# Channel stage in tiles of 512 and 256 tokens instead of 384, with u kept in blocks of 128 tokens

**Profile.** One profiled execution on the slowest core, in us unless ns is written; L12 is line 12 of the kernel. 1 busy time (PEld: TensorE's weight loads), 2 busy tenths in 40 slices (PEclk: granted clock), 3 DMA queues, 4 the chain that ended last, 5 costly groups with the idle time before them and its releaser, 6 DMA issues.

```text
span 787.9 us, 13313 instructions
## 1 busy us (share of the span) xinstructions
PE 773.1 (98%) x4938; PEld 679.3 (86%) x4938; DVE 309.4 (39%) x626; ACT 261.4 (33%) x660; POOL 208.3 (26%) x170
## 2 busy tenths in 40 slices
PE   8999999999999999999999999999999999999997
PEld 4555555579898989898988999999999999999997
DVE  4455556545554545555475303303212132121211
ACT  6777888853232332313114222201002011020110
POOL 0444455443444444433450098000000000000000
PEclk9999999999999999999999999999999999999999
DMA  7556665531000000000044000000000000000001
GB/s 223 156 176 195 186 181 181 167 91 48 0 0 0 0 0 0 0 0 0 0 160 161 1 1 1 1 1 40 0 40 0 0 40 0 40 0 0 40 0 40
DMA packets 26736, 42.72 MB, mean 54 GB/s; under 512 B 3664, under 2 KB 15696, under 8 KB 26704
## 3 DMA queue, kind: packets, MB, share of 16 engines
q1 hardware_dynamic: 26704, 42.29, 16.8%
HBM read 37.49 MB, written 4.79 MB: 54 GB/s over the span
## 4 chain that ended last, share of the span: by engine, by line
PE 84%; DMA 8%; issue 3%; ACT 2%; DVE 2%; SPq 1%; DVEq 0%; ACTq 0%
PE PS L351 76%; DMA SPREAD<-inverse 5%; DMA inverse<-PT 3%; PE PS L377 2%; PE PS L396 2%; ACT PT L851 1%; PE PS L424 1%; DVE NMAX L595 1%; ACT PR L826 1%; PE PS L528 1%; PE PS L410 1%; SPq L276 1%; PE PS L445 0%; PE PS L531 0%; DVE XU L799 0%
## 5 line engine op out<-in xcount | busy, mean ns | idle before, releaser
L946 ACT ACTIVATE HH<-PS 128x384 fp32r<-128x384 f32 x72 | 35.4, 492 | 239.1 <-PE PS L351 239.1
L351 PE MATMUL PS<-HH,C_LO 128*128 128x384 f32 x288 | 96.2, 334 | 0.0
L351 PE MATMUL PS<-UH,C_HI 128*128 128x384 f32 x288 | 96.2, 334 | 0.0
L351 PE MATMUL PS<-UL,C_HI 128*128 128x384 f32 x288 | 96.2, 334 | 0.0
L351 PE MATMUL PS<-UH,C_LO 128*128 128x384 f32 x288 | 96.2, 334 | 0.0
L351 PE MATMUL PS<-HH,C_HI 128*128 128x384 f32 x288 | 96.2, 334 | 0.0
L351 PE MATMUL PS<-HL,C_HI 128*128 128x384 f32 x288 | 96.2, 334 | 0.0
L791 DVE SCALAR_TENSOR_TENSOR HL<-PS,HH 128x384 fp32r<-128x384 f32 x72 | 40.1, 558 | 117.2 <-ACT HH L946 117.2
L595 DVE TENSOR_REDUCE NMAX<-PS 128x1 f32<-128x64 f32 (+2 forms) x144 | 63.5, 485 | 53.9 <-PE PS L377 53.2
L826 ACT ACTIVATE PR<-PS,NMAX 128x64 f32<-128x64 f32 (+2 forms) x144 | 75.1, 532 | 23.2 <-DVE NMAX L595 22.6
L396 PEld LDWEIGHTS PS<-IDF,PR 128*128 128x128 f32 x400 | 43.0, 140 | 35.4 <-ACT PR L826 21.9
(11 more groups left out here) (98 smaller groups left out, 1470.5 us busy)
## 6 DMA issues: line engine op xcount, KB each, us to landing
KR<-in_kT SPq DMA_DIRECT2D x15, 576.0 KB, 4.1
C_RAW<-in_w_c SPq DMA_DIRECT2D x2, 3072.0 KB, 10.6
QR<-in_qT SPq DMA_DIRECT2D x16, 320.0 KB, 3.6
SPREAD<-inverse SPq DMA_DIRECT2D x32, 144.0 KB, 3.1
VB<-in_v SPq DMA_DIRECT2D x16, 256.0 KB, 3.2
out<-XU SPq DMA_DIRECT2D x5, 768.0 KB, 3.3
WKR_RAW<-in_w_kr SPq DMA_DIRECT2D x8, 384.0 KB, 4.0
WV_RAW<-in_w_v SPq DMA_DIRECT2D x8, 256.0 KB, 4.4
```

The source lines that it names most:

```text
L351: last = nc.tensor.matmul(o, a, b, start=start and i == 0, stop=stop and i == n - 1)
L946: nc.scalar.activation(HH[:, f, :], PS[:, f % 3, 0:TILE], ACT.Relu).then_inc(h_hi, 1)
```

**Old kernel.**

| What | Value |
|---|---|
| median of three runs | 786.44 us |
| profiled execution: time | 789.7 us |
| profiled execution: span | 787.9 us |
| TensorE matmul busy | 773.1 us (98%) |
| TensorE weight load busy | 679.3 us (86%) |
| VectorE busy | 309.4 us (39%) |
| ScalarE busy | 261.4 us (33%) |
| six largest matmul groups (128x384, channel stage) | 96.2 us busy each, 334 ns mean, 288 each |

**Computes.**

```python
# 1. attention, causal in blocks of 64, 4 x 8 heads of 64
attn = softmax(where(block_i >= block_j, q @ k.T / 8, -1e9)) @ v
# 2. gated feed-forward, x_prev is x one token earlier
k = maximum((mu_k * x + (1 - mu_k) * x_prev) @ w_k, 0)        # 512 -> 1024
x = sigmoid((mu_r * x + (1 - mu_r) * x_prev) @ w_r) * (k * k @ w_v)
# 3. token stage, then channel stage
h = maximum(x.T @ w_tok1, 0) @ w_tok2                         # over the 576 tokens, 576 -> 256 -> 576
u = x + h.T
out = u + maximum(u @ w_ch1, 0) @ w_ch2                       # 512 -> 1536 -> 512
```

**Change tried.** The channel stage takes four tiles of 512 tokens in a loop and one of 256 behind it. u is laid out in blocks of 128 tokens, each with four feature groups of 128, so that a tile is four blocks, or two. HL is split over two places in memory. The token stage's regions become 256 and 320 tokens for the even batches, 320 and 256 for the odd ones, and a region of 320 is copied into u by two instructions. In the last tile the last three hidden groups are taken feature group by feature group, so that the four outputs come ready nine matmuls apart instead of three. The output tensor's layout in memory follows u.

```diff
-REGIONS = (((0, TILE), (TILE, S)), ((0, HT), (HT, S)))
+REGIONS = (((0, 4 * BLOCK), (4 * BLOCK, S)), ((0, 5 * BLOCK), (5 * BLOCK, S)))
+CT = 4 * P
+CTILES = -(-B * S // CT)
+CLAST = B * S - (CTILES - 1) * CT
...
+        def u_of(block, n):
+            return XU[:, bass.ds(block * D, n * D)]
+        def feature_of(block, n, d):
+            return u_of(block, n).rearrange("p (b c q) -> p c b q", b=n, c=CD)[:, d, :, :]
+        def low_h(f, n):
+            return HL_FRONT[:, f, 0:n] if f < NF2 - 2 else HL_BACK[:, f - NF2 + 2, 0:n]
...
-            with pe.Fori(0, TILES) as t:
+            def weighted(width, f, d):
+                ws = slice(f * D + d * P, f * D + d * P + P)
+                mm = three(PS[:, 4 + d, 0:width], [(C2_HI[:, ws], C2_LO[:, ws], HH[:, f, 0:width], low_h(f, width))],
+                           f == 0, f == NF2 - 1)
+                if f == NF2 - 1:
+                    mm.then_inc(y_ready, 1)
+            def channels(t, width):
+                blocks = width // P
                 pe.wait_ge(us_hi, t + 1)
                 pe.wait_ge(us_lo, t + 1)
                 for f in range(NF2):
...
-                    three(PS[:, f % 3, 0:TILE],
-                          [(C1_HI[:, fs[c]], C1_LO[:, fs[c]], UH[:, :, c, :], UL[:, :, c, :]) for c in range(CD)],
+                    three(PS[:, f % 3, 0:width],
+                          [(C1_HI[:, fs[c]], C1_LO[:, fs[c]], UH[:, 0:blocks, c, :], UL[:, 0:blocks, c, :]) for c in range(CD)],
                           True, True).then_inc(h_ready, 1)
...
-                for f in range(NF2):
+                tail = 3 if width == CLAST else 0
+                for f in range(NF2 - tail):
...
+                if tail:
+                    pe.wait_ge(h_hi, t * NF2 + NF2)
+                    pe.wait_ge(h_lo, t * NF2 + NF2 + H_FREE)
+                    for d in range(CD):
+                        for f in range(NF2 - tail, NF2):
+                            weighted(width, f, d)
+            with pe.Fori(0, CTILES - 1) as t:
+                channels(t, CT)
+            channels(CTILES - 1, CLAST)
...
+                first = 9 * g + 4 * e
                 for d in range(CD):
                     for r, (lo, hi) in enumerate(REGIONS[e]):
                         act.wait_ge(u_ready, 8 * batch + 2 * d + r + 1)
                         src = PS[:, turned_bank(batch, d, r), 0:hi - lo]
...
+                        at0 = lo + HALF if e else lo
+                        if hi - lo == 5 * BLOCK:
+                            half = slice(0, HALF) if e else slice(4 * BLOCK, 5 * BLOCK)
+                            nc.scalar.copy(u_of(first if e else first + 4, 1)[:, P * d + (HALF if e else 0):P * d + (P if e else HALF)],
+                                           src[:, half]).then_inc(u_done, 1)
+                            src, at0 = (src[:, BLOCK:5 * BLOCK], P) if e else (src[:, 0:4 * BLOCK], at0)
+                        nc.scalar.copy(feature_of(first + at0 // P, 2, d), src.rearrange("p (b q) -> p b q", q=P)).then_inc(u_done, 1)
```

More of the change, by code:

```diff
@@ L114, in program @@
         C2_HI = at("C2_HI", R + 118784, [NC2], F32R)
[L115 to L118, removed]
+        HH = at("HH", R + 24576, [NF2, CT], F32R)
+        HL_FRONT = at("HL_FRONT", R + 49152, [NF2 - 2, CT], F32R)
+        HL_BACK = at("HL_BACK", TOK + 16384, [2, CT], F32R)
+        UH = at("UH", TOK, [CT // P, CD, P], F32R)
+        UL = at("UL", TOK + 8192, [CT // P, CD, P], F32R)
         POFF = [P * (j // 2 + 1) * (j // 2) + P * (j // 2 + 1) * (j % 2) for j in range(NB)]
@@ L195, in xu @@
             return XU[:, bass.ds(tile * SLOT + offset, size)]
-        def halves_of(tile, d):
-            return xu(tile, 0, CD * TILE).rearrange("p (h c n) -> p c h n", h=2, c=CD)[:, d, :, :]
+        def u_of(block, n):
[4 more added lines that the diff above has]
+            return HL_FRONT[:, f, 0:n] if f < NF2 - 2 else HL_BACK[:, f - NF2 + 2, 0:n]
         def mix_bank(batch, m):
@@ L332, in _ @@
                          w_c2.rearrange("(c p) n -> p c n", p=P)).then_inc(c2_in, 16)
-            with sp.Fori(0, TILES - 1) as t:
+            with sp.Fori(0, CTILES - 1) as t:
                 sp.wait_ge(y_done, t * CD + CD + Y_FREE)
-                sp.dma_start(out[t], xu(t, 0, CD * TILE)).then_inc(out_done, 16)
+                sp.dma_start(out[:, bass.ds(t * 4 * D, 4 * D)], u_of(t * 4, 4)).then_inc(out_done, 16)
+            last = slice((CTILES - 1) * 4 * D, B * S // P * D)
             for d in range(CD):
[L337 to L340, removed]
+                sp.wait_ge(y_done, (CTILES - 1) * CD + d + 1 + Y_FREE)
+                sp.dma_start(out[:, last].rearrange("p (b c q) -> p c b q", c=CD, q=P)[:, d, :, :],
+                             feature_of((CTILES - 1) * 4, CLAST // P, d)).then_inc(out_done, 16)
+            sp.wait_ge(out_done, 16 * (CTILES - 1 + CD))
         @block.tensor
@@ L497, in tokens_in @@
                 if batch:
-                    pe.wait_ge(u_done, 8 * batch - 6 + U_FREE)
+                    pe.wait_ge(u_done, 12 * batch - 9 + U_FREE)
                 for m in range(MT):
@@ L516, in transposed_x @@
                 elif batch:
-                    pe.wait_ge(u_done, 8 * batch - 4 + 2 * d + U_FREE)
+                    pe.wait_ge(u_done, 12 * batch - 6 + 3 * d + U_FREE)
                 ds = slice(P * d, P * d + P)
@@ L567, in _ @@
                     if f in (0, 2):
-                        pe.wait_ge(u_done, 26 + 3 * f + U_FREE)
+                        pe.wait_ge(u_done, 39 + 9 * f // 2 + U_FREE)
                     pe.wait_ge(h_lo, t * NF2 + f - 2 + H_FREE)
                     fs = [slice(c * FF2 + f * P, c * FF2 + f * P + P) for c in range(CD)]
-                    three(PS[:, f % 3, 0:TILE],
-                          [(C1_HI[:, fs[c]], C1_LO[:, fs[c]], UH[:, :, c, :], UL[:, :, c, :]) for c in range(CD)],
+                    three(PS[:, f % 3, 0:width],
+                          [(C1_HI[:, fs[c]], C1_LO[:, fs[c]], UH[:, 0:blocks, c, :], UL[:, 0:blocks, c, :]) for c in range(CD)],
                           True, True).then_inc(h_ready, 1)
@@ L776, in _, with split_u, hidden, output @@
                     split_x(1, range(4, GCH))
-            def split_u(t):
+            def split_u(t, width):
                 if later(t):
                     dve.wait_ge(h_ready, t * NF2)
-                src = xu(t, 0, CD * TILE)
-                dst = [x[:, :, :, :].rearrange("p c h n -> p (c h n)") for x in (UH, UL)]
-                nc.vector.tensor_copy(dst[0], src).then_inc(us_hi, 1)
+                blocks = width // P
+                src = u_of(t * 4, blocks)
+                high, lower = (x[:, 0:blocks, :, :].rearrange("p b c q -> p (b c q)") for x in (UH, UL))
+                nc.vector.tensor_copy(high, src).then_inc(us_hi, 1)
                 dve.wait_ge(us_hi, t + 1)
-                nc.vector.tensor_tensor(dst[1], src, dst[0].bitcast(F32), ALU.subtract).then_inc(us_lo, 1)
-            def hidden(t):
+                nc.vector.tensor_tensor(lower, src, high.bitcast(F32), ALU.subtract).then_inc(us_lo, 1)
+            def hidden(t, width):
                 for f in range(NF2):
                     dve.wait_ge(h_hi, t * NF2 + f + 1)
-                    nc.vector.scalar_tensor_tensor(out=HL[:, f, :], in0=PS[:, f % 3, 0:TILE], scalar=0.0,
-                                                   in1=HH[:, f, :].bitcast(F32), op0=ALU.max, op1=ALU.subtract).then_inc(h_lo, 1)
-            def output(t):
+                    nc.vector.scalar_tensor_tensor(out=low_h(f, width), in0=PS[:, f % 3, 0:width], scalar=0.0,
+                                                   in1=HH[:, f, 0:width].bitcast(F32), op0=ALU.max, op1=ALU.subtract).then_inc(h_lo, 1)
+            def output(t, width):
                 dve.wait_ge(us_lo, t + 1)
@@ L797, in output @@
                     dve.wait_ge(y_ready, t * CD + d + 1)
-                    ys = halves_of(t, d)
-                    nc.vector.tensor_tensor(ys, PS[:, 4 + d, 0:TILE].rearrange("p (h n) -> p h n", h=2), ys,
+                    ys = feature_of(t * 4, width // P, d)
+                    nc.vector.tensor_tensor(ys, PS[:, 4 + d, 0:width].rearrange("p (b q) -> p b q", q=P), ys,
                                             ALU.add).then_inc(y_done, 1)
@@ L804, in _ @@
             dve.wait_ge(a_ready, 8)
[L805 to L813, removed]
+            dve.wait_ge(u_done, 24 + U_FREE)
+            split_u(0, CT)
+            dve.wait_ge(u_done, 48 + U_FREE)
+            with dve.Fori(0, CTILES - 2) as t:
+                hidden(t, CT)
+                split_u(t + 1, CT)
+                output(t, CT)
+            hidden(CTILES - 2, CT)
+            split_u(CTILES - 1, CLAST)
+            output(CTILES - 2, CT)
+            hidden(CTILES - 1, CLAST)
+            output(CTILES - 1, CLAST)
         @block.scalar
@@ L935, in _, with relus @@
                         src = PS[:, turned_bank(batch, d, r), 0:hi - lo]
[L936 to L943, removed]
```

(12 more changed lines are left out.)

**Forecast.** The prediction took TensorE to bound the kernel where the change acts, with no wait to remove in the channel stage. Its terms summed as 786.4 - 4.1 - 1.9 - 0.2 = 780.2 us, range 778.5 to 783.0 us.

**After the run.** The edit saved 0.85% of the run time.

The changed kernel took 781.05 us (median of four runs, 780.13 to 781.89). The kernel before has now run four times, with a median of 787.01 us; the medians differ by 6.0 us. The ratio to the kernel before is on record as 0.9915, with a 95% interval of 0.9898 to 0.9931, which is about 6.7 us less (5.4 to 8.0).

The account below looks back on a forecast made before the run.

Parts of the forecast that it names:

- 4.1 us in the channel stage: Channel stage: 1152 matmuls of 512 columns and 288 of 256 replace 1728 of 384, 299.5 to 295.4 us.
- The token stage's term: Token stage: 32 sixes with regions of 256 and 320 take 0.80 us instead of 0.86 us, gaining 1.9 us.
- the line by width: TensorE matmul cost: 128 columns cost 0.0531 us, plus about 0.014 us per matmul independent of width; 256 columns take 0.120 us.
- The term of the end: Kernel end: last VectorE add has 256 columns instead of 384; with smaller stores, worth 0.2 us.
- The way to a slower kernel: Last tile: weight loads of 188 ns set the 256-column distance, 54.1 instead of 34.6 us, kernel about 800 us; slower chance 0.03.

**Why the prediction was right, and where its sum was off.**

The forecast was 780.2 us, from 778.5 to 783.0 us, made of three gains: 4.1 us in the channel stage, 1.9 us in the token stage and 0.2 us at the end. The measured 781.05 us lies in the range, and by the ratio 6.7 us were gained. That the time was met to 0.9 us is partly luck: the four runs of one kernel alone spread over about 2 us, and of the three terms one was too large by 0.3 us and another too small by 1.1 us.

**The main cause is the number of matmuls in the channel stage, which is bound by TensorE from its first matmul to its last; it makes 3.8 us of the gain.** At equal columns the change issues 1440 matmuls instead of 1728, and a matmul has a part that does not depend on its width. The distances show it at three widths: 0.120 us for 256 columns, 0.1733 us for 384 and 0.2267 us for 512. At the granted clock of 1.00 in the profile (the 2.4 GHz level), one column per cycle would be 0.1067, 0.1600 and 0.2133 us; what is left is 0.013 us at each. The forecast had taken this from the 384- and 512-column distances, called it about 0.014 us and extrapolated to 256 columns, which the last tile then met. The stage fell from 299.4 to 295.6 us, 3.8 us against 4.1, and the distances of its 1440 matmuls fill it, so it still holds no wait. With 576 of these matmuls cut in two, tiles and waits unchanged, the stage took 303.3 us and the kernel 788.65 us, 1.000 of the kernel before as timed beside it; with the tiles put back to 384 tokens and everything else as changed, the stage took 299.4 us and the kernel 785.33 us, 0.9966 of the kernel before. The 576 added matmuls cost 0.0134 us each, at which price the 288 saved are worth 3.9 us. So neither the number of tiles, nor the layout, nor a wait made the gain.

The Trainium skill, "TensorE: Matmul & The Clock Gate", section "Back-to-back issue gap", gives N / 2.4 + 2.5 ns, at the 2.4 GHz level, as what it calls the isolated gap from one matmul to the next. The trace agrees with the slope and not with the constant, which is 13 ns here; by the 2.5 ns of the Trainium skill the 288 matmuls saved would have been worth an estimated 0.7 us instead of the 3.8 us measured. The same section of the Trainium skill has about 131 ns for 512 columns in a stream of weight loads and matmuls; here such a stream takes 227 ns, so that figure doesn't hold for these operands.

**The token stage's term was right in size, and half right in where it sits.** A six is three matmuls of one region of tokens and three of the other. The forecast read from the sixes of 192 and 384 columns (0.86 us where the line by width gives 0.80) that the 192-column ones lie above the line, and that 256 and 320 would lie on it. After the change a six takes 0.80 us, and the stage 63.0 us instead of 65.0. With only the regions put back the stage took 65.0 us again, and the kernel 783.73 us, 0.9933 of the kernel before. The starts inside a six of the kernel before show where the 0.06 us were:

```profile
480.80 0.25 PE L351 MATMUL PS<-T_HI,AH 128*128 128x192 f32 x1
...
481.11 0.36 PE L351 MATMUL PS<-T_HI,AH 128*128 128x384 f32 x1
481.31 0.34 PE L351 MATMUL PS<-T_LO,AH 128*128 128x384 f32 x1
...
481.66 0.25 PE L351 MATMUL PS<-T_HI,AH 128*128 128x192 f32 x1
```

The three of 192 columns take 0.31 us where the line gives 0.28, and the three of 384 take 0.55 us where it gives 0.52, all of it in the first one behind the change of width (0.20 us). So about half of the excess stood with the 384-column matmuls, in the mixture of widths. Why it stood there was not tried.

**The term of the end was mis-sized: 0.2 us forecast, 1.3 us measured.** The step that failed was to price the last add and somewhat smaller stores at 0.2 us together, and to leave out the queue of issues between them. Up to the end of the last add 0.2 us were indeed gained. But before, the four stores were issued back to back, 0.63 us each, while the outputs came ready 0.52 us apart, so the last issue came at 785.1 us, 0.6 us after the last add had ended. With nine matmuls between outputs (1.08 us) no issue waits for another and each takes 0.39 us, which is worth 0.5 us; and a store lands in 1.8 us instead of 2.4, which is worth 0.6 us. The stretch from the last matmul's start to the end was 4.3 us before the change and 3.0 us after it; with the outputs three matmuls apart again and all else as changed it was 3.6 us in the one profile of it, with the last issue 0.5 us late and a landing of 2.0 us. So the staggering took the queue away, and most of the shorter landing came with the narrower tile and the layout, which were not told apart at this width. The order of the last matmuls was part of the change and had no term of its own in the forecast.

**The way to a slower kernel did not come.** It was that a weight load, on record with 188 ns, might set the distance of the 256-column matmuls. The weight loads of the last tile are on record as follows (xcount | busy us, mean ns | idle before):

```profile
L363 PEld LDWEIGHTS PS<-HH,C_HI 128*128 128x128 f32 x48 | 9.2, 192 | 0.0
```

192 ns each, while the matmuls they belong to start 120 ns apart: a recorded length is not a distance, for weight loads as for matmuls.

The terms measured in the trace add up to 3.8 + 2.0 + 1.3 = 7.1 us, inside the 5.4 to 8.0 us of the timed runs. The profiled spans differ by 8.7 us; the other 1.6 us lie in the attention, whose code is the same. It took from 170.1 to 172.3 us in six profiles of this kernel and its variants. Both long values, 172.0 and 172.3 us, come from kernels with the old regions of the token stage, behind the attention; but four runs of the one with only the regions put back had spans from 780.8 to 783.1 us, so 2 us come and go in one kernel. They are not counted for the change, and their cause stays open.

**What to carry to other kernels.**

Where a stage keeps TensorE busy without a gap, read the distance between starts at two widths: the slope is the price of columns, which retiling can't lower, and what is left over is the price of each matmul, which wider tiles save. Price a split of an awkward size by the same line, and look for matmuls that lie above it: here 256 and 320 cost less than 192 and 384 for the same 576 columns, 0.80 us against 0.86 us for three of each. At the end of a kernel, lay the last outputs' ready times beside the times of their stores' issues; if the issues follow back to back, spreading the outputs by reordering work that must be done anyway takes the queue away.

**What the hardware showed that was not expected.**

- A store's issue on SyncE did not always take the same time. With 128 KB and the same layout it took 0.39 us spread out; in close order the first, which followed none, took 0.41 us and the three behind it 0.46 to 0.50 us. Landing went with it: 1.8 us spread out, 2.0 us close.
- With 192 KB it took 0.63 us in the kernel before, in close order, and 0.39 us spread out with tiles of 384 tokens; landing took 2.4 and 2.1 us. Here the first of the close four, which followed none, took 0.67 us already, so the close order does not explain it. The layout of u differs between the two kernels; what in it counts was not tried.
- The part of a matmul that does not depend on width was the same, 0.013 us, at 256, 384 and 512 columns, and 0.0134 us when measured by adding 576 matmuls. Whether it belongs to the change of weights or to the issue of the matmul was not tried: every matmul of the profile has its own weight load (4650 of each).
